# Windowed attention with sink keys: the order of TensorE's work inside a unit

## The edit

The sink product of a unit moves from ahead of its value products to behind them: the first value product now starts the accumulation in bank 6, and the sink product, where there is one, ends it and signals `values_done`. The scores of unit n + 3 move from ahead of `to_row(n - 1)` to behind it, and the ranks of a batch, once in 24 units, now come ahead of the scores too. The wait for `oT_kept` in `sinks` goes, since `to_row(n - 1)` has made the same wait just before.

```diff
-            def sinks(n):
-
-                if n:
-                    pe.wait_ge(oT_kept, n)
-                g, t = divmod(n, QT)
-                if t == 0:
-                    pe.wait_ge(v_loaded[g % 2], 32 * (g // 2) + 32)
-                if t >= 2:
-                    pe.wait_ge(sinks_spread, sinks_until(n) + 1)
-                    pe.matmul(bank[6][:, 0:P], v_sink[g % 2][:, :],
-                              sink_cols[n % 2][:, :, :].rearrange("p a c -> p (a c)"), start=True, stop=False,
-                              skip_group_check=True)
-
             def values(n):
                 g, t = divmod(n, QT)
                 tiles = key_tiles(t)
+                if t == 0:
+                    pe.wait_ge(v_loaded[g % 2], 32 * (g // 2) + 32)
                 pe.wait_ge(pT_kept, n + 1)
                 for w, tile in enumerate(tiles):
                     for hd in range(2):
                         col = (len(tiles) * hd + w) * P
                         mm = pe.matmul(bank[6][D * hd:D * hd + D, 0:P], v_in[g % 2][:, tile, D * hd:D * hd + D],
-                                       pT[n % 2][:, col:col + P], start=t < 2 and w == 0, stop=w == len(tiles) - 1,
+                                       pT[n % 2][:, col:col + P], start=w == 0, stop=t < 2 and w == len(tiles) - 1,
                                        skip_group_check=True)
                         if w == hd == 0 and (n + 3) % QT == QT - 1:
 
                             mm.then_inc(qk_free, 1)
+                if t >= 2:
+                    pe.wait_ge(sinks_spread, sinks_until(n) + 1)
+                    mm = pe.matmul(bank[6][:, 0:P], v_sink[g % 2][:, :],
+                                   sink_cols[n % 2][:, :, :].rearrange("p a c -> p (a c)"), start=False, stop=True,
+                                   skip_group_check=True)
                 mm.then_inc(values_done, 1)
 
...
                 for n in range(NUNITS):
                     if n + 1 < NUNITS:
                         turn_probs(n + 1)
-                    if n + 3 < NUNITS:
-                        scores(n + 3)
                     b, c = divmod(n, UPB)
                     if b and c == 12:
 
...
                     if n:
                         to_row(n - 1)
-                    sinks(n)
+                    if n + 3 < NUNITS:
+                        scores(n + 3)
                     values(n)
```

## The program it belongs to

```python
# attention, (batch 4, heads 8, seq 768, head_dim 64), n_sink 4, window 128
scores = scale * np.matmul(q, k.transpose(0, 1, 3, 2))
is_sink = pos[None, :] < int(n_sink)
rel = pos[:, None] - pos[None, :]
in_window = (rel >= 0) & (rel < int(window))
scores = np.where(is_sink | in_window, scores, -1000000000.0)
scores = scores - np.max(scores, axis=-1, keepdims=True)
a = np.exp(scores)
a = a / (np.sum(a, axis=-1, keepdims=True) + 1e-09)
attn_out = np.matmul(a, v)
# then x = attn_out as (3072, 512); a mixture of 8 experts, each token to its best one,
# x -> gate * (relu(x @ w1[e]) @ w2[e]); then a maxout layer of three products and an output product
```

## The kernel as it stood

| | |
|---|---|
| time, median of 3 | 1034.24 us (1032.62 to 1035.98) |
| the profiled execution | 1035.98 us, span 1034.3 us |
| busy in the span | PE 963.5 us (93%), PEld 761.2 (74%), DVE 401.8 (39%), ACT 310.1 (30%), POOL 95.3 (9%) |
| chain that ended last | PE 91%, DVE 5% |
| of it the lines of the change's stage | L482 scores 5%, L524 values 5%, L494 transposes 5%, L501 row product 4%, L513 sinks 1% |
| 180 to 210 us | PE 29.84 us busy, DVE 21.52, ACT 19.84, POOL 3.59; granted clock 1.00 |

### Profiler output for the unedited kernel

One profiled execution on the slowest core, in us unless ns is written; L12 is line 12 of the kernel. 1 busy time (PEld: TensorE's weight loads), 2 busy tenths in 40 slices (PEclk: granted clock), 3 DMA queues, 4 the chain that ended last, 5 costly groups with the idle time before them and its releaser, 6 DMA issues.

```text
span 1034.3 us, 15703 instructions
## 1 busy us (share of the span) xinstructions
PE 963.5 (93%) x5166; PEld 761.2 (74%) x5166; DVE 401.8 (39%) x1308; ACT 310.1 (30%) x755; POOL 95.3 (9%) x175
## 2 busy tenths in 40 slices
PE   3999999995499999999999957999999999999998
PEld 2666666664388888778888746888888888888887
DVE  4667676665732233342223365312313213123120
ACT  2566666665211121221121233121211111212111
POOL 2111303132100000000000013010000100000000
PEclk9999999998699999999999988999999999999999
DMA  4355546451631111241111113020020200100001
GB/s 100 122 180 170 196 155 199 139 194 43 230 128 41 41 41 41 84 160 41 41 41 41 41 41 102 1 72 11 1 81 0 61 20 0 41 1 11 31 1 41
DMA packets 35987, 76.99 MB, mean 74 GB/s; under 512 B 7520, under 2 KB 9568, under 8 KB 35936
## 3 DMA queue, kind: packets, MB, share of 16 engines
q1 hardware_dynamic: 22048, 49.55, 14.3%
q0 software_dynamic: 6080, 19.93, 6.4%
q10 hardware_dynamic: 7808, 6.87, 2.1%
HBM read 52.74 MB, written 23.59 MB: 74 GB/s over the span
## 4 chain that ended last, share of the span: by engine, by line
PE 91%; DVE 5%; DMA 1%; issue 1%; ACT 1%; POOL 0%; DVEq 0%; ACTq 0%; POOLq 0%
PE bank L626 22%; PE bank L628 22%; PE bank L627 22%; PE bank L482 5%; PE bank L524 5%; PE bank L494 5%; PE bank L501 4%; PE bank L653 2%; PE bank L513 1%; PE bank L697 1%; PE bank L621 1%; DMA limits_i<-in_window 1%; DVE masked L990 1%; DVE w_lo L1263 0%; DVE w_lo L1309 0%
## 5 line engine op out<-in xcount | busy, mean ns | idle before, releaser
L628 PE MATMUL bank<-yT_hi,m_lo 128*128 128x512 f32 x432 | 168.3, 390 | 0.0
L755 ACT ACTIVATE probs<-masked,row_min 128x264 f32<-128x264 f32 (+1 forms) x192 | 93.4, 487 | 94.2 <-DVE row_min L990 94.2
L627 PE MATMUL bank<-yT_lo,m_hi_b 128*128 128x512 f32 x288 | 112.2, 390 | 0.0
L626 PE MATMUL bank<-yT_hi,m_hi_b 128*128 128x512 f32 x288 | 112.2, 390 | 0.0
L1395 DVE TENSOR_TENSOR b_sb<-bank,a_sb 128x512 f32<-128x512 f32 x36 | 24.9, 691 | 187.7 <-PE bank L628 187.7
L626 PE MATMUL bank<-w_hi,xT_hi 128*128 128x512 f32 x208 | 85.2, 410 | 9.3 <-DVE w_lo L1263 5.0
L628 PEld LDWEIGHTS bank<-yT_hi,m_lo 128*128 128x128 f32 x432 | 81.1, 188 | 16.8
L626 PE MATMUL bank<-w_hi,hT_hi 128*128 128x512 f32 x208 | 83.7, 402 | 5.1 <-DVE w_lo L1263 5.1
L628 PE MATMUL bank<-w_hi,xT_lo 128*128 128x512 f32 x208 | 83.1, 399 | 0.0
L627 PE MATMUL bank<-w_lo,xT_hi 128*128 128x512 f32 x208 | 83.0, 399 | 0.0
L914 ACT ACTIVATE gT_hi<-g_sb 128x512 fp32r<-128x512 f32 x36 | 22.8, 632 | 200.1 <-DVE g_sb L1398 200.1
(11 more groups left out here) (189 smaller groups left out, 1552.8 us busy)
## 6 DMA issues: line engine op xcount, KB each, us to landing
w_sb<-in_moe_w SPq DMA_DIRECT2D x4, 2048.0 KB, 9.1
xr<-x_sorted POOLq DMA_DIRECT2D x28, 256.0 KB, 3.0
y_sorted<-y ACTq DMA_DIRECT2D x26, 256.0 KB, 2.0
kT<-in_k_t SPq DMA_DIRECT2D x16, 400.0 KB, 3.7
qT<-in_q_t SPq DMA_DIRECT2D x16, 384.0 KB, 3.1
v_in<-in_v_p SPq DMA_DIRECT2D x16, 384.0 KB, 2.9
out<-o_sb SPq DMA_DIRECT2D x24, 256.0 KB, 2.0
m_sb<-in_moe_w SPq DMA_DIRECT2D x6, 768.0 KB, 6.2
```

The lines of the kernel that those rows point to most:

```text
L626: pe.matmul(psum, a_hi, b_hi, start=first, stop=False)
L627: pe.matmul(psum, a_hi, b_lo, start=False, stop=False)
L628: return pe.matmul(psum, a_lo, b_hi, start=False, stop=last)
L755: last = act.activation(probs[n % 2][:, hd, 0:win_of(t)], masked[n % 2][:, hd, 0:win_of(t)], ACT.Exp, bias=row_min[:, n % 2, hd:hd + 1], s ...
```

## Timing with the edit

New time over old: 1.0093, so slower.

| | before | after |
|---|---|---|
| time, median of 5 | 1035.97 us (1032.62 to 1037.04) | 1045.88 us (1041.47 to 1046.20) |
| ratio of after to before | | 1.0093, 95% interval 1.0065 to 1.0119: slower |
| span of the profiled execution | 1034.3 us | 1043.2 us |
| last start of a row product in the profile | 246.5 us | 255.4 us |

The whole of the 8.9 us between the two spans has arisen by the end of the attention stage, so nothing behind it needs an explanation. The page of the kernel after: busy time of each engine, the chain by engine, and the masks of the scores with VectorE's idle time before them; then the masks' line of the page before.

A forecast was written before the change was run, and what follows sets the result against it. The prediction took TensorE to bound the attention stage; its terms summed to -0.4 us a pair, -6.4 us over 16 pairs, about 1 us back for the ranks, giving 1028.7 us, between 1020 and 1039.

The forecast's parts named there:

- TensorE sets the pace: Attention stage, up to about 246 us: the chain goes from one TensorE piece to the next with nothing between.
- changes between full products: TensorE: changing between full, half-row and half-column products costs about 0.15 us; four changes a unit before, three after with sinks.
- transposes behind sinks: TensorE, units with sinks: transposes directly following the sinks get cheaper, -0.15 us each, four times per head pair.
- Sinks behind values: TensorE, units with sinks: sinks following the half-column values get dearer, +0.15 us each, four times per head pair.
- Row product behind transposes: TensorE: row product directly following transposes takes 0.32 us instead of 0.44, -0.12 each, five times per head pair.
- Behind four transposes of about 0.44: Copy of oT, with only transposes to hide behind: its 0.30 plus 0.04 us should just fit behind four.
- Two transposes at a new pair: New head pair: the oT copy does not fit behind two transposes (0.22 us), +0.2 us once in six units.
- Late masks: Other side: late masks or oT copy show in more units, kernel about 1040 us; slower overall had chance 0.2.
- The ranks, now ahead of the scores: Ranks standing ahead of the scores: give back about 1 us of the gain over the whole kernel.
- The sum: All terms together: -0.4 us a pair, -6.4 us over 16 pairs, about 5.5 us less after the ranks.

## Review

### Why the prediction was wrong

**The main cause.** The forecast was 1028.7 us, between 1020 and 1039, and the kernel took 1045.88. The new order is itself faster, by 0.98 us a head pair, but it puts the row product so close behind the values and sinks whose result it needs that the round trip no longer hides: values and sinks on TensorE, VectorE's copy of their result to `oT`, and back to TensorE, where `oT` is the row product's stationary operand, the one loaded as weights (its load shows as 128x128, the size of `oT`, and its matmul as 128x144). This costs 1.63 us a pair. Measured by removing it: with the changed order and the row product one unit later (two buffers for the copy) a pair took 12.80 us, with the changed order as it stands 14.44, with the old order 13.79 with or without the later row product. The kernel went from 1035.97 to 1045.88 us; with the new order and the round trip out of the way it took 1018.27, with the old order and the later row product 1033.47.

**That TensorE sets the pace, and that changes between full products (transposes, row product, sinks; weight loads of 128x128), half-row ones (scores; 64x128) and half-column ones (values; 128x64) cost something, their weights not being loaded ahead.** The pace held only where no round trip was exposed. The loads are as I read them. In all seven traces, 30 to 240 us, where no operand is awaited, the first weight load of a group behind one of another kind starts only 0.07 us before the modelled end of the matmul in front (the median of each of the nine pairs of neighbours that occur), and 0.12 to 0.35 us behind the load in front; behind one of the same kind, with the operand ready, it starts 0.27 to 0.29 us before that end. In the kernel before, these are the four changes of a unit with sinks (behind the load in front: transposes 0.17, scores 0.17, row product 0.12 or 0.34, values 0.12), and after, the three (scores 0.15, values 0.12 or 0.35, sinks 0.17), while the transposes' load then starts 0.08 before the sinks' load ends. The cost held for the full products: transposes behind sinks took 0.15 us less (four of them 0.44 for 0.59), four times a pair, as forecast; for sinks and row product see below. What a change costs scores or values is not shown, since in no run do they stand behind their own kind.

**Sinks behind values at +0.15.** The pieces of the chain say +0.20 (0.42 for 0.22), four times a pair, so 0.2 us a pair more than forecast.

**Row product behind transposes at -0.12, five times a pair.** This gave nothing after the change: 0.46 for 0.44. It was read from one piece of 0.32 in the last units of the kernel before, and that piece had itself part of the weight load in it: the load started at 242.80, 0.20 us before the modelled end of the transposes, for 0.27 once the row product is one unit later, where it takes 0.25, with the new order in the steady units and with the old order in the same last units. So the gain was there to be had, -0.19 six times a pair, and the wait took all of it.

**That the copy, exposed by the move of the scores, costs nothing "Behind four transposes of about 0.44".** This is the step that failed. I set the copy's 0.30 and 0.04 against 0.44 and put this wait at nothing in five units of six, forgetting that `oT` is the stationary operand of the row product. In the kernel after its weight load never starts less than 0.05 us behind the end of the copy, and in 91 of 96 cases right then (8 of 96 in the kernel before), so what has to fit behind the transposes is the copy and the load of the weights. In one unit of the kernel after, the sinks end at 204.96, the copy runs from 205.00 to 205.29, and the weights begin to load at 205.34 with the transposes ending at 205.40: so the copy itself did fit, by 0.06, and the row product still takes 0.46 for 0.25. The wait costs 0.21 us in a usual unit, about as much as the sinks lose behind the values (0.20). The sign was in the last units of the kernel before: a row product right behind its copy 0.51 us, one behind transposes 0.32. From the first transpose to the first matmul of the row product it was 0.547 us in the iterations with t = 0, 3 and 4 (t, the query tile whose values are made, 0 to 5 in a head pair), where it takes 0.437 without the wait; the other 0.10 is in the row product (0.442 for 0.341 to the scores).

**Two transposes at a new pair, +0.2 once in six.** Right in kind, under in size: 0.547 against 0.218 us with the wait removed, 0.33, and 0.10 more in the row product.

**Late masks, named only as the way to the other side.** They came once in every pair, at t = 1. There the unit before has only four value matmuls and no sinks, but the scores that now come behind the row product reach VectorE later, their masks stand ahead of the copy, and the row product is 0.29 us late (0.782 against 0.492). With the copy put ahead of the masks this wait was gone, 0.492, and most of it came back as late exponentials at t = 0 (2.387 for 2.006 us); on balance a pair took 14.32 us for 14.44, and the kernel 1039.73 us.

**The ranks, now ahead of the scores, +1 us in all.** Wrong in sign, and small: the three iterations with ranks took 2.80 us for 3.05, where others with t = 0 took 2.01 for 2.05, so about -0.6 us in all. Why was not tried.

**The sum.** Forecast -0.4 us a pair. Without the round trip, the order is worth -0.98: row product -0.19 six times, transposes -0.15 four times, sinks +0.20 four times makes -0.94. With it, +0.65. Without the wait the forecast would thus have had the right sign and been too small, since the row product was under-credited. What the wait adds, by the distances from a group's first matmul to the next group's, with and without a row product one unit later:

| ns a pair | with the wait | without | cost |
|---|---|---|---|
| transposes to row product, t = 0, 3, 4 | 3 x 547 | 3 x 437 | 330 |
| the same, t = 1 | 782 | 492 | 290 |
| the same, t = 2 | 565 | 493 | 72 |
| the same, t = 5 | 547 | 218 | 329 |
| row product to scores, six times | 6 x 442 | 6 x 341 | 606 |

That is 1.63 us a pair, of which the forecast had 0.2, and 26 us in all; the two kernels' medians differ by 27.6. The two halves of the change do not add up: the scores alone behind the row product cost 8.3 us, the sinks alone behind the values 4.6, both together 9.6, all by their ratios.

**Why the profile hid it.** For 30 to 225 us the view of waits puts only 3.5 us to this cause, in the kernel after (L501 is the row product, L1023 the copy):

```profile
PE bank L501 <- DVE oT L1023: 3.5, 18, 0.4
```

For the whole span, the row product's line says in its idle times, which count the weight loads too:

```profile
  DVE oT L1023: 27.1, 100
```

and the same line in the old order, with the row product a unit later and its copy long done (L1032 is the copy):

```profile
  DVE oT L1032: 15.9, 45
```

The first is far too low, since the row product that waits for its weights is drawn as a longer piece of TensorE and not as idle (its two matmuls 0.51 us from the start of their weight load, for 0.41 where the weights were there). The last can't be a wait for the copy in the loop: that copy had been done for a unit, and there such a load stands behind the scores, a product of another kind. The 15.9 us over 45 times are 0.35 each, and the values' loads behind the scores show as much with no operand awaited, in the changed order with the later row product (20.6 us over 60 times in 30 to 225 us). Neither number would have settled the matter; the kernel without the dependence did.

What stays open: how the 0.20 of the sinks behind the values splits between waiting for the values to end and the load of the sinks' own weights was not tried.

### What to carry to other kernels

When products are regrouped on TensorE, write down for each product when its stationary operand is ready, and ask that copy plus weight load fit behind what now stands between. The loop here, bound by TensorE (93% busy), hid a round trip that the better order exposed, at 1.63 us a pair. Where that threatens, make the consumer one unit later, with a second buffer, together with the regrouping: here the later consumer alone brought 0.15%, not clear of noise (1033.47 us), the regrouping alone a loss (1045.88), and both together 17 us. To see such a wait, compare a group's piece of the chain with its shortest length anywhere in the traces, rather than look for idle time.

### What the runs showed of the hardware

- The weights of a product that follows one of the same kind loaded while that one still ran, where the operand was there: at 211.03 under transposes that end at 211.30 by the profile's model, and 0.27 to 0.29 us before that end in the medians. This was worth about 0.10 us for the row product (row product to scores 0.341 for 0.442). Behind a product of another kind the load came only 0.07 us before the modelled end, in all seven traces.
- The row product, a full product of 144 columns, took 0.25 us in the chain behind transposes, 0.44 behind half-row scores and 0.51, from its start, when it had to wait for its own weights behind an exposed copy. I had taken the 0.44 as nearly its own price.
- At the change from half-column values to a full product 0.15 to 0.20 us were lost, against the same product behind a full one: four transposes 0.59 for 0.44, sinks 0.42 for 0.22.
- From VectorE's copy to the first matmul behind it the chain shows 0.04 us, and from TensorE's last matmul to the copy 0.02.
